# Score matmuls on 64-row halves of the array, keys stored once, and the PSUM banks dealt out anew, in a kernel of attention, experts and MLP

## The chip, the cores and the metric

The kernel runs as one program on one core of a Trainium2 chip. The metric is the device time of one execution in microseconds (us). Engines are named as in the profile: PE (TensorE matmuls), PEld (its weight loads), DVE (VectorE), ACT (ScalarE), POOL (GpSimd), SP (SyncE, which issues most of the DMAs; its queue is SPq).

## The reference, cut to what matters

Three stages follow each other: masked attention, a top-1 mixture of experts, and a two-layer MLP. The change touches the attention alone.

```python
def _attn_ref(q, k, v):                 # 4 batches, 8 heads, 576 positions, 64 per head, float32
    ...
    scores = scale * np.matmul(q, k.transpose(0, 1, 3, 2))
    mask_local = (rel >= 0) & (rel < stride)                      # stride 32, heads 0 to 3
    mask_strided = (rel >= 0) & (pos[None, :] % stride == pos[:, None] % stride)   # heads 4 to 7
    scores = np.where(masks, scores, -1e9)
    attn = np.exp(scores - max); attn = attn / (sum + 1e-09)
    return np.matmul(attn, v)
    ...
x = _moe_ref(attn_out as 2304 x 512, ...)     # skip gate, 8 experts, 512 -> 1024 -> 512
return _moe2_ref(x, ...)                      # 512 -> 2048 -> 512
```

## The kernel before

Every engine has its own instruction stream, written out by hand; semaphores alone tie the streams together. The attention does one batch after another. A batch has 11 groups: 6 local ones (heads 0 to 3, 96 queries against 128 keys) and 5 strided ones (heads 4 to 7; 126 queries against 126 keys in groups 6 to 9, 72 against 72 in group 10). A group always holds four heads.

- Queries and keys come in by DMA, are put in order (DVE for the first batch, POOL and ACT later) and are transposed by PE in 16 chunks per batch (`chunk`, L1299, into two banks). Chunk copies bring them to `qt` and `kt`: chunks 9 and 11 on DVE (L987), all others on ACT (L784). `qt` holds two heads one above the other on 128 partitions. `kt` holds each head on its own, with the other 64 partitions zero, so a key chunk takes two copies of 64 partitions. The zeros are written by two memsets on DVE at the start (L971, L978).
- `scores(b, g)` on PE (L1312, L1321): one bf16 matmul puts the mask into the bank for all four heads, then four float32 matmuls with 128 contraction rows add the scores. The trace shows each float32 matmul as two instructions, so four heads are 8. Scores have two banks in turn.
- `scores_less_max` on DVE: row maximum (`mx`, L994), then subtraction into `sc` (L1001). `exps` on ACT (L791). `probs(b, g)` on PE transposes the four heads (L1333); ACT copies the result to `pt` (L800). `values(b, g)` on PE multiplies with `vs` (L1346). `normalised` on DVE adds 1e-9 (`den`, L1010), inverts (L1014) and multiplies into `xo` (L1021). Probabilities and values have two banks each, so group g waits for the reader of group g - 2.
- In step s PE does: chunks of this or the next batch, `scores(s)`, `probs(s-2)`, `values(s-3)`. DVE does in step s, interleaved: `mx(s)`, `den(s-3)`, `sc(s)`, reciprocal, `xo(s-3)`. At the turn of a batch (`head`) the last groups of one batch are done between chunks 8 to 11 and groups 0 and 1 of the next.
- SP waits for each `xo`, stores it (`x_store`, L380), and issues the loads of the next batch behind it: one DMA for a local group's values (L390), four for a strided group's (L395), and q and k of the batch after the next (L403). `xo` has six buffers, so `xo` of local group g waits until the store of strided group g + 6 of the batch before has landed.
- After the last `xo` PE goes on with transposes for the router (L1419, L1426, L1436), then experts (L1481, L1497) and MLP (L1568, L1587).

## Time and profile before

| | us |
|---|---|
| median of 3 runs | 777.68 |
| lowest, highest | 777.25, 777.89 |
| profiled execution, whole time | 777.04 |
| its span | 775.0 |
| busy in the span: PE, PEld | 715.4 (92%), 663.4 (86%) |
| busy in the span: DVE, ACT, POOL | 276.1 (36%), 262.1 (34%), 183.9 (24%) |

The span is what the profiler saw between first and last instruction; 2.0 us lie around it. Busy times of PE are those of pipelined matmuls, so they say that work was there, not that the array was full. In timelines a row gives the start, the duration of all instructions of the row, the engine, the line, the operation, what it writes and reads, how many there are, and in brackets how long the engine was idle before and what ended that. The attention takes about the first 152 us of the span.

### The profile page before, as it was taken

The numbers are of one execution on the slowest core, as the hardware profiler recorded it, in microseconds if no ns is written. First come the engines' busy times: TensorE is split into PE (matmuls) and PEld (weight loads), VectorE is DVE, ScalarE is ACT, GpSimd is POOL, SyncE is SP. The second block draws the span as 40 slices with busy tenths as digits, with TensorE's granted clock in tenths as the row PEclk, the third lists the DMA queues.
The fourth block names the chain that finished last, engine by engine and source line by source line (L and its number), as shares of the span: only waits on it lengthen the run. The fifth ranks groups of instructions, "written<-read, shape, count | busy, mean of one in ns | idle before, by whom it ended". The sixth has DMA issues, their size and how long they took to land.

```text
span 775.0 us, 12847 instructions
## 1 busy us (share of the span) xinstructions
PE 715.4 (92%) x4627; PEld 663.4 (86%) x4627; DVE 276.1 (36%) x577; ACT 262.1 (34%) x522; POOL 183.9 (24%) x185
## 2 busy tenths in 40 slices
PE   2989989991999999998999999999999999999994
PEld 2888878871999999997898999999998989899993
DVE  4667757757000000004323242333224333323221
ACT  4687776550111221113222222222222232223221
POOL 2120100103786667533000500230050013001001
PEclk9999999995899999999999999999999999999997
DMA  8483745788799999953000300120030012001001
GB/s 175 111 185 99 189 125 168 235 266 197 221 316 329 316 301 315 328 167 100 1 1 1 122 1 1 41 82 1 0 120 1 0 41 81 0 0 41 1 1 41
DMA packets 72920, 91.46 MB, mean 118 GB/s; under 512 B 26704, under 2 KB 47728, under 8 KB 72881
## 3 DMA queue, kind: packets, MB, share of 16 engines
q1 hardware_dynamic: 63537, 65.35, 29.5%
q0 software_dynamic: 8288, 25.57, 11.6%
q8 instruction: 24, 0.39, 0.2%
q10 hardware_dynamic: 1056, 0.02, 0.1%
q14 instruction: 15, 0.12, 0.0%
HBM read 73.91 MB, written 17.01 MB: 117 GB/s over the span
## 4 chain that ended last, share of the span: by engine, by line
PE 79%; SPq 6%; ACT 4%; DVE 4%; issue 3%; DMA 3%; another core or an unknown queue 2%; POOLq 0%; POOL 0%; ACTq 0%; DVEq 0%
PE psum L1568 26%; PE psum L1587 26%; PE psum L1481 9%; PE psum L1497 8%; SPq L395 4%; ACT kt L784 2%; PE psum L1321 2%; PE psum L1346 1%; DMA wg<-in_moe_w_skip_dram 1%; PE psum L1419 1%; SPq L380 1%; PE psum L1436 1%; PE psum L1507 1%; PE psum L1299 1%
## 5 line engine op out<-in xcount | busy, mean ns | idle before, releaser
L1568 PE MATMUL psum<-x2h,wih 128*128 128x384 f32 x384 | 130.6, 340 | 1.9 <-DVE x2l L1241 1.9
L1259 DVE SCALAR_TENSOR_TENSOR g_act<-g_raw 128x384 f32<-128x384 f32 x96 | 53.6, 558 | 219.3 <-ACT g_raw L947 205.5
L1568 PE MATMUL psum<-x2h,wil 128*128 128x384 f32 x384 | 129.5, 337 | 0.0
L1568 PE MATMUL psum<-x2l,wih 128*128 128x384 f32 x384 | 129.0, 336 | 0.0
L947 ACT ACTIVATE g_raw<-psum 128x384 f32<-128x384 f32 x96 | 47.2, 492 | 235.2 <-PE psum L1568 226.9
L1587 PE MATMUL psum<-woh,g_l 128*128 128x512 f32 x288 | 114.0, 396 | 0.0
L1587 PE MATMUL psum<-wol,g_h 128*128 128x512 f32 x288 | 113.7, 395 | 0.0
L1587 PE MATMUL psum<-woh,g_h 128*128 128x512 f32 x288 | 112.1, 389 | 0.7 <-DVE g_l L1263 0.7
L745 POOL DMA_INDIRECT out_dram<-o_sb,idxo x18 | 18.9, 1050 | 337.8 <-ACT o_sb L942 334.1
L1481 PE MATMUL psum<-xt,wring 128*128 128x160 f32 x512 | 81.2, 306 | 0.7 <-ACT xt L873 0.6
L1497 PE MATMUL psum<-hp,wring 128*128 128x160 f32 x512 | 77.4, 299 | 0.0
L1568 PEld LDWEIGHTS psum<-x2h,wih 128*128 128x128 f32 x384 | 72.2, 188 | 5.7 <-DVE x2l L1241 2.1
L1481 PEld LDWEIGHTS psum<-xt,wring 128*128 128x128 f32 x512 | 74.3, 195 | 1.2 <-ACT xt L873 0.8
L1568 PEld LDWEIGHTS psum<-x2l,wih 128*128 128x128 f32 x384 | 72.1, 188 | 3.4
L1263 DVE TENSOR_TENSOR g_l<-g_act,g_h 128x384 fp32r<-128x384 f32 x96 | 53.7, 559 | 56.9 <-ACT g_h L952 55.7
L1497 PEld LDWEIGHTS psum<-hp,wring 128*128 128x128 f32 x512 | 72.1, 190 | 0.0
L1568 PEld LDWEIGHTS psum<-x2h,wil 128*128 128x128 f32 x384 | 72.0, 188 | 0.0
L952 ACT ACTIVATE g_h<-g_act 128x384 fp32r<-128x384 f32 x96 | 50.4, 525 | 60.1 <-DVE g_act L1259 58.9
L1587 PEld LDWEIGHTS psum<-woh,g_l 128*128 128x128 f32 x288 | 54.0, 187 | 11.5
L1587 PEld LDWEIGHTS psum<-woh,g_h 128*128 128x128 f32 x288 | 54.1, 188 | 10.0 <-issue 0.7
L1587 PEld LDWEIGHTS psum<-wol,g_h 128*128 128x128 f32 x288 | 54.0, 188 | 9.1
L893 ACT ACTIVATE hp<-psum 128x160 f32<-128x160 f32 x64 | 19.4, 304 | 100.9 <-PE psum L1481 95.9
(173 smaller groups left out, 896.0 us busy)
## 6 DMA issues: line engine op xcount, KB each, us to landing
wring<-in_moe_w_dram SPq DMA_DIRECT2D x64, 512.0 KB, 8.5
y_rows<-zrow SPq DMA_DIRECT2D x1, 4800.0 KB
q_st<-in_q_dram SPq DMA_DIRECT2D x8, 576.0 KB
k_st<-in_k_dram SPq DMA_DIRECT2D x8, 576.0 KB
x_sb<-x_rows SPq DMA_DIRECT2D x4, 1024.0 KB, 5.9
stage<-in_moe_w_in_dram POOLq DMA_DIRECT2D x4, 1024.0 KB, 8.4
stage<-in_moe_w_out_dram POOLq DMA_DIRECT2D x4, 1024.0 KB, 9.8
vs<-in_v_dram SPq DMA_DIRECT2D x20, 128.0 KB, 7.0
```

Source lines behind the costliest of these rows:

```text
L395: eng.dma_start(vs[0:G["m"], g, h, 0:DH], src).then_inc(s_v[g], 16)
L745: pool.indirect_dma_start(out=out, out_offset=bass.IndirectOffsetOnAxis(ap=idxo[:, j:j + 1].bitcast(U32), axis=0), in_=o_sb[:, j, :], in_o ...
L784: last = act.activation(dst, src, ACT.Copy)
L893: act.activation(hp[:, f % 4, :], bank[f % 2][:, 0:TILE], ACT.Relu).then_inc(s_hp, 1)
L947: act.activation(g_raw[:, f % 2, :], bank[f % 2][:, 0:MT * P], ACT.Copy).then_inc(s_mr, 1)
L952: act.activation(g_h[:, f % 2, :], g_act[:, f % 2, :], ACT.Copy).then_inc(s_mh, 1)
L1259: dve.scalar_tensor_tensor(out=g_act[:, f % 2, :], in0=g_raw[:, f % 2, :], scalar=LEAK, in1=g_raw[:, f % 2, :], op0=ALU.mult, op1=ALU.max) ...
L1263: dve.tensor_tensor(g_l[:, f % 2, :], g_act[:, f % 2, :], g_h[:, f % 2, :].bitcast(F32), ALU.subtract).then_inc(s_ml, 1)
L1481: last = pe.matmul(bank[f % 2][:, 0:TILE], wring[:, 2 * u_, w_], xt[:, T.par, c, :], start=(c == 0), stop=(c == KD - 1))
L1497: last = pe.matmul(Y[:, c, 0:TILE], wring[:, 2 * u_ + 1, w_], hp[:, f % 4, :], start=(f == 0), stop=(f == FC - 1))
L1568: last = pe.matmul(bank[f % 2][:, 0:MT * P], wt[:, c, f * P:(f + 1) * P], xp[:, T.par, c, :], start=(c == 0 and n == 0), stop=(c == KD - 1 ...
L1587: last = pe.matmul(bank[4 + j][:, :], gt[:, f % 2, j * P:(j + 1) * P], wt[:, f // 4, w_], start=(f == 0 and n == 0), stop=(f == FC2 - 1 an ...
```

## The change

The keys get the layout of the queries: `kt` has two heads one above the other, and no zeros beside them. A key chunk is one copy of 128 partitions. The four score matmuls of a group contract 64 rows each: even heads on partitions 0 to 63, odd heads on 64 to 127. The built program gives them 64x128 tiles of the array, at row 0 and at row 64; every matmul around them (mask, transposes, values) has a 128x128 tile. The even heads go to one bank, the odd heads to the bank behind it, so a group of scores takes two banks (2 and 3, or 4 and 5), and the mask is added by two matmuls of half the width. Probabilities are left with bank 6 and values with bank 7: `probs` of group g now waits for ACT's copy of group g - 1, and `values` of group g for `xo` of group g - 1. Heads 1 and 2 change places in `sc` and `pt`. The two large memsets of `kt` become one of 64 columns per partition; POOL and SP are as before.

```diff
-    kt = at(a, "kt", [P, 2, 4, STRIDE + S])
+    kt = at(a, "kt", [P, 4, STRIDE + S])
...
-        SCO = [bank[i].rearrange("m (h w) -> m h w", h=4) for i in (2, 3)]
-        PTP = [bank[i][:, :].rearrange("m (h w) -> m h w", h=4) for i in (4, 5)]
-        OP = [bank[i][:, 0:4 * (DH + 1)].rearrange("m (h d) -> m h d", h=4) for i in (6, 7)]
+        SCO = [psum[:, 512 * i:512 * i + 1024].rearrange("m (o r) -> m o r", o=2)[:, :, 0:2 * P].rearrange(
+            "m o (i w) -> m o i w", i=2) for i in (2, 4)]
+        PTP = bank[6][:, :].rearrange("m (h w) -> m h w", h=4)
+        OP = bank[7][:, 0:4 * (DH + 1)].rearrange("m (h d) -> m h d", h=4)
...
-                for dst, src in chunk_copies(n):
-                    last = act.activation(dst, src, ACT.Copy)
-                last.then_inc(s_tqa, 1)
+                dst, src = chunk_copies(n)
+                act.activation(dst, src, ACT.Copy).then_inc(s_tqa, 1)
...
-            dve.memset(kt[:, :, 0:2, :], 0.0).then_inc(s_vz, 1)
+            dve.memset(kt[:, 0:2, 0:STRIDE], 0.0).then_inc(s_vz, 1)
...
-                if hs == 0:
-                    dve.memset(kt[:, :, 2:4, :], 0.0).then_inc(s_vz, 1)
...
-                pe.matmul(bk, identb[0:m_n, 0:m_n], maskb[0:m_n, kind:kind + 1, 0:w_n].to_broadcast([m_n, 4, w_n]), start=True, stop=False)
+                for o in range(2):
+                    pe.matmul(bk[:, o, :, :], identb[0:m_n, 0:m_n],
+                              maskb[0:m_n, kind:kind + 1, 0:w_n].to_broadcast([m_n, 2, w_n]),
+                              start=True, stop=False)
...
-                    last = pe.matmul(bk[:, h, :], qt[:, pr, qs], kt[:, h % 2, pr, ks],
-                                     start=False, stop=(h == 3))
+                    rows = slice(DH * (h % 2), DH * (h % 2) + DH)
+                    last = pe.matmul(bk[:, h % 2, h // 2, :], qt[rows, pr, qs], kt[rows, pr, ks],
+                                     start=False, stop=(h >= 2))
...
             def probs(b, g):
...
-                if g >= 2:
-                    pe.wait_ge(s_pte, NG * b + g - 1)
-                elif not (isinstance(b, int) and b == 0) and g == 0:
+                if g >= 1:
+                    pe.wait_ge(s_pte, NG * b + g)
+                elif not (isinstance(b, int) and b == 0):
                     pe.wait_ge(s_pte, NG * b)
...
             def values(b, g):
...
-                if g >= 2:
-                    pe.wait_ge(s_xo, NG * b + g - 1)
-                elif not (isinstance(b, int) and b == 0) and g == 0:
+                if g >= 1:
+                    pe.wait_ge(s_xo, NG * b + g)
+                elif not (isinstance(b, int) and b == 0):
                     pe.wait_ge(s_xo, NG * b)
```

At the turn of a batch PE's stream reads as follows before the change (transposes of group 10's probabilities, then scores of groups 0 and 1 of the next batch with the values of groups 9 and 10 between; a row is one or more matmuls, the shape that of the output, "waits" the semaphores in front).

```order
L1333 MATMUL psum<-ident,sc 72x72 x3
L1309 REGISTER_ALU [waits s_tqa]
L1312 MATMUL psum<-maskb,identb 96x512 [waits s_sub]
L1321 MATMUL psum<-kt,qt 96x128 x4
L1346 MATMUL psum<-vs,pt 126x65 [waits s_xo,s_v9,s_pte]
L1346 MATMUL psum<-vs,pt 126x65 x3
L1312 MATMUL psum<-maskb,identb 96x512
L1321 MATMUL psum<-kt,qt 96x128 x4
L1346 MATMUL psum<-vs,pt 72x65 [waits s_xo,s_v10,s_pte]
L1346 MATMUL psum<-vs,pt 72x65 x3
```

The same place of PE's stream with the change (lines stand eight or four numbers lower, or a few more).

```order
L1329 MATMUL psum<-ident,sc 72x72 x3
L1301 REGISTER_ALU [waits s_tqa]
L1305 MATMUL psum<-maskb,identb 96x256 [waits s_sub]
L1305 MATMUL psum<-maskb,identb 96x256
L1317 MATMUL psum<-kt,qt 96x128 x4
L1342 MATMUL psum<-vs,pt 126x65 [waits s_xo,s_v9,s_pte]
L1342 MATMUL psum<-vs,pt 126x65 x3
L1305 MATMUL psum<-maskb,identb 96x256 x2
L1317 MATMUL psum<-kt,qt 96x128 x4
L1342 MATMUL psum<-vs,pt 72x65 [waits s_xo,s_v10,s_pte]
L1342 MATMUL psum<-vs,pt 72x65 x3
```

No block has moved; the mask is two matmuls, and the wait on `s_xo` in front of each block of values is now for the group just before it, where it was for the one before that.

ACT's stream at the start of the program before the change (chunk copies 0 to 8 and 10).

```order
L784 ACTIVATE qt<-psum 128x4x72 x2
L784 ACTIVATE kt<-psum 64x4x72 x4
L784 ACTIVATE qt<-psum 128x4x72 x2
L784 ACTIVATE kt<-psum 64x4x72 x4
L784 ACTIVATE qt<-psum 128x72x4
L784 ACTIVATE kt<-psum 64x72x4 x2
```

And with the change.

```order
L781 ACTIVATE qt<-psum 128x4x72 x2
L781 ACTIVATE kt<-psum 128x4x72 x2
L781 ACTIVATE qt<-psum 128x4x72 x2
L781 ACTIVATE kt<-psum 128x4x72 x2
L781 ACTIVATE qt<-psum 128x72x4
L781 ACTIVATE kt<-psum 128x72x4
```

Half of the key copies are gone, and each of the others covers 128 partitions.

## Rows read from the trace of the kernel before

**Rows 1.** Chain that ended last, 100 to 240 us: start, duration, what.
```profile
100.46 5.55 DMA x_rows<-xo
...
151.80 0.43 DVE xo L1021
152.27 3.34 PE psum L1419 x16
```

**Rows 2.** Timeline of ACT, steps 8 and 9 of the first batch.
```profile
43.09 2.80 ACT L784 ACTIVATE kt<-psum 64x288 f32<-64x288 f32 x4
45.91 0.59 ACT L800 ACTIVATE pt<-psum 126x504 f32<-126x504 f32 x1
...
47.86 1.20 ACT L784 ACTIVATE qt<-psum 128x288 f32<-128x288 f32 x2
48.85 0.63 ACT L800 ACTIVATE pt<-psum 126x504 f32<-126x504 f32 x1
```

**Rows 3.** Timeline of SP's DMA issues.
```profile
17.00 17.22 SPq L395 DMA_DIRECT2D vs<-in_v_dram  x20
...
83.48 1.25 SPq L380 DMA_DIRECT2D x_rows<-xo  x1
...
100.46 0.86 SPq L380 DMA_DIRECT2D x_rows<-xo  x1
```

**Rows 4.** Timeline of DVE, turn from batch 1 to 2, and group 3 of batch 2.
```profile
91.94 0.42 DVE L1021 TENSOR_TENSOR xo<-psum,den 126x256 f32<-126x256 f32 x1
...
93.14 0.69 DVE L994 TENSOR_REDUCE mx<-psum 96x4 f32<-96x512 f32 x1
...
106.24 0.42 DVE L1021 TENSOR_TENSOR xo<-psum,den 96x256 f32<-96x256 f32 x1 [2.80 <-DMA x_rows<-xo]
...
116.83 0.43 DVE L1021 TENSOR_TENSOR xo<-psum,den 126x256 f32<-126x256 f32 x1
```

**Rows 5.** Timeline of PE in the last batch.
```profile
139.10 1.04 PE L1321 MATMUL psum<-kt,qt 128*126 128x126 f32 x8
139.97 0.49 PE L1333 MATMUL psum<-ident,sc 96*128 96x96 f32 x4
140.31 0.82 PE L1346 MATMUL psum<-vs,pt 128*96 128x65 f32 x8
...
142.49 0.82 PE L1346 MATMUL psum<-vs,pt 128*96 128x65 f32 x8
...
144.66 0.99 PE L1346 MATMUL psum<-vs,pt 126*126 126x65 f32 x8
```

**Rows 6.** Timeline of DVE in the last batch.
```profile
141.16 0.16 DVE L1010 TENSOR_SCALAR den<-psum 96x4 f32<-96x4 f32 x1 [0.19 <-PE psum L1346]
...
142.04 0.42 DVE L1021 TENSOR_TENSOR xo<-psum,den 96x256 f32<-96x256 f32 x1
...
145.69 0.16 DVE L1010 TENSOR_SCALAR den<-psum 126x4 f32<-126x4 f32 x1 [0.47 <-PE psum L1346]
...
146.58 0.42 DVE L1021 TENSOR_TENSOR xo<-psum,den 126x256 f32<-126x256 f32 x1
...
150.66 0.16 DVE L1010 TENSOR_SCALAR den<-psum 126x4 f32<-126x4 f32 x1 [0.85 <-PE psum L1346]
...
151.07 0.42 DVE L1021 TENSOR_TENSOR xo<-psum,den 126x256 f32<-126x256 f32 x1
```

**Rows 7.** Stretches: length, busy time and count per engine, PE's granted clock, DMA.
```profile
108.20:111.70 3.50, 1.40 (x16) 1.11 (x16) 2.23 (x6) 3.43 (x6) 0.00 (x0) 1.00 0.28 63
111.70:115.10 3.40, 3.40 (x18) 3.32 (x17) 0.68 (x1) 3.06 (x6) 0.00 (x0) 0.50 0.88 213
...
122.00:125.40 3.40, 3.40 (x21) 3.26 (x19) 2.11 (x5) 1.71 (x3) 0.00 (x0) 0.51 0.73 190
```

**Rows 8.** Timeline of PE in the router: 128-row tiles, then tiles of 32 rows.
```profile
158.47 1.03 PE L1419 MATMUL psum<-ident,x_sb 128*128 128x128 f32 x8
159.43 0.29 PE L1426 MATMUL psum<-ident,lt 18*128 18x18 f32 x2
```

More of the change, by code:

```diff
@@ L328, in chunk_copies @@
             pr, kind, hf = CH[n]
-            made = []
-            for h in range(1 + kind):
-                rows = slice(DH * h, DH * h + DH) if kind else slice(0, P)
-                t = kt[rows, h, pr, :] if kind else qt[rows, pr, :]
-                src = TQ[n % 2][rows]
-                if pr < 2:
-                    lo = STRIDE if kind else 0
-                    v_ = t[:, lo:lo + S].rearrange("d (p c) -> d c p", c=8)[:, 4 * hf:4 * hf + 4, :]
-                else:
-                    v_ = t[:, 0:S].rearrange("d (r c j) -> d c j r", r=4, c=8, j=STEPS)
-                    v_ = v_[:, 4 * hf:4 * hf + 4, :, :]
-                    src = src.rearrange("d c (j r) -> d c j r", r=4)
-                made.append((v_, src))
-            return made
+            t = kt[:, pr, :] if kind else qt[:, pr, :]
+            src = TQ[n % 2]
+            if pr < 2:
+                lo = STRIDE if kind else 0
+                v_ = t[:, lo:lo + S].rearrange("d (p c) -> d c p", c=8)[:, 4 * hf:4 * hf + 4, :]
+            else:
+                v_ = t[:, 0:S].rearrange("d (r c j) -> d c j r", r=4, c=8, j=STEPS)
+                v_ = v_[:, 4 * hf:4 * hf + 4, :, :]
+                src = src.rearrange("d c (j r) -> d c j r", r=4)
+            return v_, src
         def half_load(eng, e_, n):
@@ L837, in _ @@
                 chunk(0, n)
-            act.wait_ge(s_vz, 4)
             head(0)
@@ L976, in _ @@
                     dve.tensor_copy(to, what).then_inc(s_in[hs], 1)
[L977 to L979 removed]
+            dve.wait_ge(s_vz, 3)
             dve.wait_ge(s_wgh, 1)
@@ L985, in chunk @@
                 dve.wait_ge(s_tq, len(CH) * b + n + 1)
-                for dst, src in chunk_copies(n):
-                    last = dve.tensor_copy(dst, src)
-                last.then_inc(s_tqv, 1)
+                dst, src = chunk_copies(n)
+                dve.tensor_copy(dst, src).then_inc(s_tqv, 1)
             def scores_less_max(b, g):
                 G = GROUPS[g]
-                bk = SCO[g % 2][0:G["m"], :, 0:G["w"]]
+                bk = SCO[g % 2][0:G["m"], :, :, 0:G["w"]]
+                mx_ = mx[0:G["m"], g % 2, :].rearrange("m (o i) -> m o i", o=2)
                 dve.wait_ge(s_s, NG * b + g + 1)
-                dve.reduce_max(mx[0:G["m"], g % 2, :], bk, AX.X).then_inc(s_mx, 1)
+                dve.reduce_max(mx_, bk, AX.X).then_inc(s_mx, 1)
                 yield
@@ L1009, in normalised @@
                 dve.wait_ge(s_pv, NG * b + o + 1)
-                dve.tensor_scalar(den[0:O["m"], o % 2, 0, :], OP[o % 2][0:O["m"], :, DH],
+                dve.tensor_scalar(den[0:O["m"], o % 2, 0, :], OP[0:O["m"], :, DH],
                                   1e-9, None, ALU.add).then_inc(s_dn, 1)
@@ L1327, in probs @@
                 pe.wait_ge(s_exp, NG * b + g + 1)
-                if g >= 2:
-                    pe.wait_ge(s_pte, NG * b + g - 1)
-                elif not (isinstance(b, int) and b == 0) and g == 0:
+                if g >= 1:
+                    pe.wait_ge(s_pte, NG * b + g)
+                elif not (isinstance(b, int) and b == 0):
                     pe.wait_ge(s_pte, NG * b)
                 for h in range(4):
-                    last = pe.transpose(PTP[g % 2][0:G["w"], h, 0:G["m"]],
+                    last = pe.transpose(PTP[0:G["w"], h, 0:G["m"]],
                                         sc[0:G["m"], g % 2, h, 0:G["w"]], ident[0:G["m"], 0:G["m"]])
```

14 lines of the change are left out of this document (6 added, 8 removed).

## The prediction

> **What bounds the kernel now.** I read the chain that ended last first. It goes through the attention to the last `xo` of the last batch, and PE starts the router 0.05 us behind it [rows 1]. From there on PE's own work carries the chain, in code that the change doesn't touch. So whatever the attention gains or loses at its end arrives at the end of the kernel one to one, and the question is where the last `xo` lands, now at 152.22 us.
>
> Then I read the timelines of the four engines, batch by batch, and found three regimes.
>
> In the first three batches two things pace the work in turn. In steps 8 and 10 it is ACT, whose key copies PE and then DVE wait for: four copies of 64 partitions take 43.09 to 45.91, 2.82 us [rows 2]. Around the turn of a batch it is SP: it needs 17 us from the store of group 6 to that of group 9 (83.48 to 100.46) [rows 3], the store lands 5.55 us later [rows 1], and only then does DVE go on with `xo` of group 3 of the next batch, after 2.80 us of waiting [rows 4].
>
> In the last batch no loads are left, and PE and DVE go in step: the blocks of values start 2.18 us apart (140.31, 142.49) [rows 5], and each starts within 0.1 us of the end of the `xo` before it (142.04 + 0.42 = 142.46) [rows 6]. That closeness is what matters for this change, since it makes that very `xo` the thing to wait for.
>
> Last, the clock: PE ran at 0.50 in two stretches of 3.4 us, the first of them right behind one in which it was busy for 1.40 of 3.50 us [rows 7].
>
> **The change part by part.**
>
> *One copy for a key chunk.* A pair of query chunks costs ACT 0.99 us until its next instruction (47.86 to 48.85), a pair of key chunks 2.82 [rows 2]: copies of 64 partitions take 0.70 each one after the other, those of 128 overlap. I take the new key copies to behave as the query copies: 1.8 us less per pair, twice in each of the three batches with a next one (steps 8 and 10), 0.9 for chunk 10. That is about 4.5 us per batch off ACT where it is waited for, 13 in all, if nothing else were late. But SP is next. From the store of group 6 to `xo` of group 3 of the next batch SP and the landing need 22.8 us (83.48 to 106.24) [rows 3, 4]; from there to `xo` of group 6 it was 10.6 (106.66 to 117.26) [rows 4], with one pair of key copies in it. So a batch can't get below about 32 where it now takes 33.8 (83.48 to 117.26): 1.8 us at most. The first batch has a limit of its own: SP is issuing values until 34.22 [rows 3], and the next queries go out only behind them; what is saved before that is waited for again. I put the gain of the first three batches at 3 us before losses.
>
> *The memsets* lie before the first chunk copies, beside DMA waits: nothing.
>
> *The wait for `xo` of the group before.* In a step of the last batch with local values the new circle is: values (140.31 to `den` at 141.16, 0.85), `den` to the end of `xo` (141.16 to 142.46, 1.30) [rows 5, 6], and some 0.05 to restart: 2.20 where it is 2.18. Six such steps: +0.1 to +0.5, I take 0.4. With strided values: 144.66 to 145.69 is 1.03, 145.69 to 147.00 is 1.31 [rows 5, 6], so 2.39 with the restart. The end of the batch is where it bites. Now PE does the values of groups 8, 9 and 10 ahead of DVE; then each must wait for the `xo` before. Without a subtraction between, `den` to the end of `xo` is 0.83 (150.66 to 151.49) [rows 6]. Group 6: 2.39; group 7, with a narrower subtraction, some 2.16; groups 8 and 9: 1.03 + 0.83 + 0.05 = 1.91 each; group 10, 72 wide, about 1.59. Sum 9.96, against 7.56 now (144.66 to 152.22) [rows 1, 5]: **+2.4 us**.
>
> *The same wait at the turn of a batch.* PE does the values of group 10 and then chunk 12 and the scores of group 2. DVE needs 0.78 us now from the end of `xo` of group 9 (92.36) to `mx` of group 2 (93.14) [rows 4]. Then PE first starts group 10's values after that `xo`: about 0.5 for them, 0.25 for the chunk, 1.1 for mask and scores (0.87 [rows 5] and the mask), 0.2 until DVE sees it, 2.1 in all: +1.3. Behind PE here stand the scores, so DVE and ACT wait as well. Before the last batch this counts: **+1.2**. At the two turns before, SP's wait takes most of it in; I put +1.5 there.
>
> *One bank for probabilities.* ACT's copy of the group before is due before the values in any case; nothing in a step, and up to 0.3 in all.
>
> *The score matmuls.* A block of 8 takes 0.87 us (139.10 to 139.97) [rows 5]. Worst, the halves don't overlap and the change of tile costs: the router changes from 128-row to 32-row tiles, and the 8 transposes before it take 0.96 us until the next starts (158.47 to 159.43) [rows 8] at the same 0.109 a piece, so 0.09 more. Two changes a group would be +0.18 on 0.87. Best, the halves overlap fully: 0.44, with the changes 0.62, that is -0.25. Of this little shows, since in most steps PE would then wait for `xo`: over the first three batches -1 to +2, in the last 0 to +1. I take +1 and 0: weight loads, one for each of the 8, have to go through as well, and I see no row with halves in use.
> The Trainium skill says that changing the tiling mode drains TensorE (TensorEngine Tiling (Array Packing), Key Properties). The 0.09 us of the router agrees, if that is the drain; by the rule the cost would be of that sort, twice a group.
>
> *Two banks, other shapes, on DVE:* as many elements as before: nothing, at worst 0.02 for each of 88 instructions, partly hidden.
>
> **The sum.** First three batches -3 + 1.5 + 1 = -0.5, turn +1.2, last batch +0.4 + 2.4: +3.5. The clock I add for itself. Two slow stretches stand in this trace, at most 1.7 us each. PE has more short waits then, so I expect one more than now on average, but PE is also less often what is waited for: +0.6, with -3 and +4 as ends. Together **+4.1 us**. The profiled execution took 777.04, so 781.1; from the median, 777.68, it is **781.8 us**. A measurement tells some 0.2%, 1.6 us, from no change.
>
> **The rivals.**
>
> *A, much slower (0.20).* The halves don't overlap, tiles cost 0.18 a group, and PE's waits pull the clock down more often. 44 groups by 0.18 is 8 us, half of it seen, and two more slow stretches of 1.7: +3.5 + 3 + 3.4, about 787. For it: the idle stretch before the slow one [rows 7]. Against: DVE's 2.80 us of waiting before it [rows 4] passed at full clock, and PE's new waits are spread, about 1 us or less each but at the turns.
>
> *B, no difference (0.17).* The early gain is larger or SP's chain shifts, and the tail's 2.4 is compensated: 776.1 to 779.2. For it: of 13 us off ACT I only let 3 through.
>
> *C, faster by the key copies (0.13).* SP's issues go quicker when stores come evenly, and the slow stretches stay away as PE is less held up by ACT. Half of the 13 us comes through, less the tail and the turn, less 2 us of clock: 777.7 - 6.5 + 4 - 2 = 773.2. It decides in favour if SP's way from group 6 to group 9 falls below some 15 us. Against: that way is back-to-back issuing.
>
> *D, faster by PE (0.05).* Halved blocks are what counts: 44 blocks by 0.43 is up to 18 us, 759 at best; with waits as they are, not over half of it, 770. Against: in the last batch DVE's part of the circle is 1.30 of 2.18 us [rows 6].
> The Trainium skill stands behind D: matmuls in distinct row groups run concurrently, starting some 4 ns apart (TensorE: Matmul & The Clock Gate, Part 3). No row here shows it.
>
> *That the change doesn't do what it says* (halves one after the other) is in A.
>
> **Chances.** The forecast's own case, 779.3 to 784.5, has 0.45. Slower by over 0.2%: 0.45 + 0.20 = 0.65; within: 0.17; faster: 0.13 + 0.05 = 0.18. The range leaves out D, the better half of C and the end of A: 775.0 to 787.0.
>
> **What would show it.** In the changed kernel's last batch, blocks of values start at the end of the `xo` before them, and from group 6's values to the last `xo` it takes about 10 us. At the turn PE is idle for some 2 us before group 10's values. Key copies take about 0.5 us each with the next behind. DVE's wait for the store before group 3's `xo` is still there. A block of scores takes between 0.55 and 1.05 us until the transposes. I am wrong if the last batch isn't longer, if DVE no longer waits for stores (then C), or if the attention ends within 1.6 us of 152.2.

## The result, and the profile after

The changed kernel is slower by 6%: 830.73 us (median of 4 runs, 822.24 to 838.18) against 777.78 us (4 runs, 777.25 to 780.22), ratio 1.0619, 95% interval 1.0575 to 1.0662. Forecast were 781.8 us and a range up to 787.0. The direction was right, the size missed by 49 us. The ratios in this document leave out one run of the changed kernel (838.18 us) and one of e3 (847.23 us), each over 1.5% above the fastest run of its kernel.

| | before | after |
|---|---|---|
| profiled execution, us | 777.04 | 822.24 |
| span, us | 775.0 | 820.1 |
| router starts, us | 152.3 | 198.1 |
| experts start, us | 196.0 | 241.1 |
| MLP starts, us | 354.8 | 400.2 |
| of the time until the router, PE's clock at its low level (1.2 GHz), us | 33.2 | 160.5 |

The starts are those of PE's first instruction of each stage. The profiled execution of the changed kernel is the fastest of its four, so it shows 45 of the median's 53 us. This whole loss lies ahead of the router; behind it nothing has changed by more than a microsecond. In the chain that ended last (start, duration, what), the router's first transposes, which stood at 152.27 [rows 1], now stand at 198.00, and the pieces ahead of them are PE's own, where they were DVE's and a store's:

```profile
165.54 1.23 PE psum L1342 x8
...
169.61 1.23 PE psum L1342 x8
...
198.00 3.64 PE psum L1415 x16
```

A step (values to values, L1342) takes 4.07 us here. Why, a table of stretches says (stretch and its length, busy time and count of PE, PEld, DVE, ACT, POOL, PE's granted clock, DMA):

```profile
102.60:116.10 13.50, 11.00 (x119) 9.32 (x117) 9.69 (x25) 8.57 (x16) 3.73 (x2) 1.00 0.45 111
116.30:146.80 30.50, 30.50 (x196) 26.05 (x196) 13.78 (x35) 13.04 (x23) 1.89 (x1) 0.50 0.44 114
147.00:160.50 13.50, 11.20 (x124) 9.77 (x124) 8.73 (x24) 8.19 (x16) 0.00 (x0) 1.00 0.41 109
160.60:184.40 23.80, 23.80 (x149) 19.89 (x149) 12.21 (x30) 8.91 (x16) 0.00 (x0) 0.50 0.40 113
```

PE is at the low level for 30.5 and 23.8 us at a stretch, and in them it is never idle. In the stretches at the high level it waits for a fifth of the time. Before the change the low level came for 3.4 us at a time [rows 7], behind a first stretch that lasted until 26.4 us. In the changed kernel that first stretch lasts until 102.5 us. The clock is recorded only where it changes, so the profile's clock column reads 1.00 there; the durations tell. A timeline of PE (start, duration, what, how many) at 30 us has the same long blocks as one at 162 us, and one at 111 us, at the high level, has short ones:

```profile
31.16 1.17 PE L1317 MATMUL psum<-kt,qt 64*96 64x128 f32 x8
32.27 0.90 PE L1329 MATMUL psum<-ident,sc 96*128 96x96 f32 x4
32.96 1.44 PE L1342 MATMUL psum<-vs,pt 128*96 128x65 f32 x8
34.20 0.68 PE L1291 MATMUL psum<-ident,k_in 72*128 72x72 f32 x4
...
111.29 0.38 PE L1305 MATMUL psum<-maskb,identb 96*96 96x256 bf16 x2
111.60 0.68 PE L1317 MATMUL psum<-kt,qt 64*96 64x128 f32 x8
112.21 1.09 PE L1342 MATMUL psum<-vs,pt 126*126 126x65 f32 x8
...
116.28 1.19 PE L1342 MATMUL psum<-vs,pt 72*72 72x65 f32 x8 [2.15 <-DVE xo L1013]
```

So there are two things to see. At the high level the change does what it says: scores take 0.61 us (111.60 to 112.21) where they took 0.87 [rows 5], the two halves do overlap. And at the low level they take 1.11 (31.16 to 32.27). That is less than full rows take at the same level (1.70, from 112.02 to 113.72 in the kernel before), but more than the 0.87 at which most of them ran before. PE is at the low level for 127 us more than before.

The rest of the schedule went much as forecast. At the turn PE waits 2.15 us for `xo` before group 10's values (last row above). A pair of key copies on ACT is now like a pair of query copies, 1.20 us, where it was 2.80 [rows 2]; this is ACT's timeline:

```profile
95.32 1.19 ACT L781 ACTIVATE qt<-psum 128x288 f32<-128x288 f32 x2
...
98.97 1.20 ACT L781 ACTIVATE kt<-psum 128x288 f32<-128x288 f32 x2
```

In the last batch (PE, from 184.4 at the high level, low again from 194.7) each block of values from group 7 on waits for the `xo` before it:

```profile
186.80 1.06 PE L1342 MATMUL psum<-vs,pt 126*126 126x65 f32 x8
...
189.35 1.06 PE L1342 MATMUL psum<-vs,pt 126*126 126x65 f32 x8 [0.37 <-DVE xo L1013]
...
191.68 1.06 PE L1342 MATMUL psum<-vs,pt 126*126 126x65 f32 x8 [0.83 <-DVE xo L1013]
...
193.77 1.11 PE L1342 MATMUL psum<-vs,pt 126*126 126x65 f32 x8 [0.77 <-DVE xo L1013]
...
195.89 1.19 PE L1342 MATMUL psum<-vs,pt 72*72 72x65 f32 x8 [1.02 <-DVE xo L1013]
```

On DVE the last `xo` begins at 197.53 and ends at 197.95 (before: 151.07 [rows 6]):

```profile
197.53 0.42 DVE L1013 TENSOR_TENSOR xo<-psum,den 72x256 f32<-72x256 f32 x1
```

### The profile page after: what moved, and what is told of

It is laid out like the page before. It is cut to its first block, busy times and chain, and to the rows that moved or that the text cites. A ratio compares the mean times of both kernels' runs of the same rounds, so it can differ in the third digit from the quotient of the medians.

```text
span 820.1 us, 12905 instructions
## 1 busy us (share of the span) xinstructions
PE 764.7 (93%) x4671; PEld 694.3 (85%) x4671; DVE 271.0 (33%) x572; ACT 244.7 (30%) x494; POOL 183.5 (22%) x185
## 4 chain that ended last, share of the span: by engine, by line
PE 89%; DVE 3%; DMA 2%; issue 2%; another core or an unknown queue 1%; ACT 1%; POOL 0%; POOLq 0%; ACTq 0%; DVEq 0%
PE psum L1564 24%; PE psum L1583 24%; PE psum L1477 8%; PE psum L1493 8%; PE psum L1342 6%; PE psum L1317 5%; PE psum L1329 4%; PE psum L1291 3%; PE psum L1305 2%; DMA wg<-in_moe_w_skip_dram 1%; PE psum L1415 1%; PE psum L1432 1%; PE psum L1503 1%; PE psum L1546 1%
## 5 line engine op out<-in xcount | busy, mean ns | idle before, releaser
L1342 PE MATMUL psum<-vs,pt 128*96 128x65 f32 (+2 forms) x352 | 58.2, 333 | 9.9 <-DVE xo L1013 9.9
L1342 PEld LDWEIGHTS psum<-vs,pt 128*96 128x96 f32 (+2 forms) x352 | 55.7, 252 | 12.6 <-issue 11.3
```

The lines of the kernel that those rows point to most:

```text
L1342: last = pe.matmul(OP[0:G["m"], h, :], pt[0:G["w"], g % 2, h % 2 * 2 + h // 2, 0:G["m"]], vs[0:G["w"], g, h, :], start=True, stop=True)
```

## The experiments

After the result there were two theories of the clock. **W**: PE's new waits for `xo` pull the clock down, as the prediction had it. **H**: score matmuls on half of the array's rows do. Each kernel below is compared by where its router starts, since what lies behind is the same in length, and by the time that PE's clock was low until then; from e9 on, by the block that was put in. In e1, e4, e5 and e6 the scores are other numbers, so tokens fall to other experts, and the whole time then isn't comparable where the experts got more work (576 instructions in place of 512 in e1, e5 and e6). Whole times are medians of 4 runs (e8: 12), and each ratio is to runs of the kernel before that were made beside them (medians 778.61 for e1 to e4, 779.13 for e5 to e8). e9 to e15 were run once each, beside single runs of the kernel before of 778.09 (e9 to e11) and 782.62 us (e12 to e15).

| kernel | router starts, us | clock low until then, us | whole, us | ratio to before, 95% |
|---|---|---|---|---|
| before | 152.3 | 33.2 | 777.78 | |
| after | 198.1 | 160.5 | 830.73 | 1.0575 to 1.0662 |
| e1, full rows | 157.0 | 37.5 | 809.12 | experts differ |
| e2, banks only | 164.9 | 42.0 | 788.23 | 1.0084 to 1.0183 |
| e3, a filler | 184.6 | 112.9 | 811.19 | 1.0348 to 1.0448 |
| e4, one half | 255.0 | 255.0 | 880.08 | 1.1266 to 1.1345 |
| e5, tile changes | 160.6 | 34.4 | 814.71 | experts differ |
| e6, key copies only | 153.4 | 37.3 | 806.39 | experts differ |
| e7, two fillers | 186.2 | 104.2 | 817.26 | 1.0455 to 1.0543 |
| e8, bridge | 152.3 | 36.2 | 777.75 | 0.9964 to 1.0007 |

### e1: the changed kernel with full rows

```diff
-                    rows = slice(DH * (h % 2), DH * (h % 2) + DH)
+                    rows = slice(0, P)
```

> The changed kernel, but each score matmul contracts all 128 rows (two heads' products summed, so the scores are other numbers, and the experts may get another share of tokens; what counts is when the router starts). Banks, waits, key copies as changed; only the 64-row tiles are gone. Theory H (the halves keep PE at 1.2 GHz): PE is at full clock from about 26 us on, scores of 8 take 0.87 us, router starts at 153 to 158 us instead of 198, whole time 778 to 788. Theory W (PE's waits on the single banks keep the clock down): clock stays down for most of the attention, router starts after 185, whole time over 810.

The router starts at 157.0, 4.7 us later than before, and the clock is low for 37.5 us, 4.3 more than before. All of the changed kernel's waits are there, with all of its banks and copies. So W falls as the cause of the long stretches, and H stands: half rows are worth 41.1 of the 45.8 us. The waits at the turns do still go ahead of low stretches in e1: two such waits end at 59.80 and 93.89 us, and the clock falls at 61.5 and 95.7. But it is back after 3.4 us each time, and behind the third wait, which ends at 127.83, it doesn't fall at all. PE's timeline in a step of e1, with the long streams back:

```profile
101.88 0.86 PE L1342 MATMUL psum<-vs,pt 128*96 128x65 f32 x8
102.58 0.42 PE L1291 MATMUL psum<-ident,k_in 72*128 72x72 f32 x4
102.83 0.38 PE L1305 MATMUL psum<-maskb,identb 96*96 96x256 bf16 x2
103.06 1.04 PE L1317 MATMUL psum<-kt,qt 128*96 128x128 f32 x8
103.93 0.50 PE L1329 MATMUL psum<-ident,sc 96*128 96x96 f32 x4
104.26 0.83 PE L1342 MATMUL psum<-vs,pt 128*96 128x65 f32 x8
```

This step takes 2.38 us (101.88 to 104.26) for the same blocks that took 4.07 above.

### e2: the banks alone

The kernel before with the changed banks and waits; keys and the 128 contraction rows as before.

```diff
-        SCO = [bank[i].rearrange("m (h w) -> m h w", h=4) for i in (2, 3)]
-        PTP = [bank[i][:, :].rearrange("m (h w) -> m h w", h=4) for i in (4, 5)]
-        OP = [bank[i][:, 0:4 * (DH + 1)].rearrange("m (h d) -> m h d", h=4) for i in (6, 7)]
+        SCO = [psum[:, 512 * i:512 * i + 1024].rearrange("m (o r) -> m o r", o=2)[:, :, 0:2 * P].rearrange(
+            "m o (i w) -> m o i w", i=2) for i in (2, 4)]
+        PTP = bank[6][:, :].rearrange("m (h w) -> m h w", h=4)
+        OP = bank[7][:, 0:4 * (DH + 1)].rearrange("m (h d) -> m h d", h=4)
...
-                if g >= 2:
-                    pe.wait_ge(s_xo, NG * b + g - 1)
+                if g >= 1:
+                    pe.wait_ge(s_xo, NG * b + g)
```

> The kernel before with the banks dealt out as in the change (two banks per group of scores, mask in two matmuls, one bank for probabilities, one for values) and nothing else: keys with zeros, 128 rows, two copies per key chunk. The right result. Theory H: full clock as before, 2 us idle before group 10's values at each turn, the last batch some 3 us longer: 781 to 788. Theory W: half clock for most of the attention, over 810.

788.23 us, 1.3% slower than before, with the router at 164.9: the deal of banks costs 12.6 us. Up to 4.4 of them (half of 8.8 us more at the low level, were PE never idle in it) are the clock's. The forecast was 781 to 788, so this lies at its upper end. The turn shows as forecast: PE waits 2.13 us before group 10's values, once in each of the three turns.

```profile
63.05 0.70 PE L1350 MATMUL psum<-vs,pt 72*72 72x65 f32 x8 [2.13 <-DVE xo L1022]
```

Against e1 this has only the double key copies on top, and it is 7.9 us later. So with these banks the single key copies are worth some 6 to 8 us (2.3 at most of the 7.9 are clock).

### e3 and e7: the changed kernel with work added for TensorE

e3 puts one bf16 matmul of 256 columns over all rows ahead of each group's mask, into a part of the bank that nobody reads; e7 puts two there.

```diff
+                pe.matmul(FIL[g % 2][0:m_n, :], identb[0:m_n, 0:m_n],
+                          maskb[0:m_n, 0:2, :].rearrange("m a b -> m (a b)"), start=True, stop=True)
```

> The changed kernel with one more bf16 matmul per group ahead of the mask, 96 or 126 rows by 256 columns, into the unused half of the first score bank: 44 matmuls of 0.21 us at the low clock, 0.11 at the high one, 5 to 9 us of added PE work. Both theories: more columns keep PE's clock up for more of the attention, so the kernel gets faster although it does more, 790 to 815; if the clock isn't a matter of how much PE streams, 835 to 840.

> The changed kernel with two added bf16 matmuls per group ahead of the mask (e3 had one), 96 or 126 full rows by 256 columns each, into the unused halves of both score banks. If full rows at work are what the clock goes by, it is high for more of the attention than in e3: router starts at 160 to 178, whole time 785 to 805, although PE does 9 to 18 us more than in the changed kernel. If e3's gain was chance: 811 or more, as each filler costs.

The changed kernel gets faster by doing more: 811.19 with one filler a group, 1.0348 to 1.0448 of before's time, where it had 1.0575 to 1.0662. One of e3's four runs is an exception, at 847.23; e7's four, from 810.74 to 819.89, all lie below the fastest of the changed kernel. The low time falls from 160.5 to 112.9 us. W says nothing of that. The second filler gives only 8.7 us less at the low level and costs more than that is worth (the router starts at 186.2, 1.6 us later), so e7's expectation was wrong. One filler brings the router 13.5 us forward, of 45.8 lost, and the second nothing more, so adding work isn't a way back to the kernel before.

### e4: all scores on rows 0 to 63

```diff
-                    rows = slice(DH * (h % 2), DH * (h % 2) + DH)
+                    rows = slice(0, DH)
```

> The changed kernel with all four score matmuls on rows 0 to 63 (odd heads get the even heads' scores, so the numbers are others and the experts' shares may be too; what counts is when the router starts). Same tile changes, same banks and waits, but no two matmuls can overlap, so a block of 8 streams for 0.87 us at full clock instead of 0.6. Theory H in the form 'overlapped halves stream for less time': clock rises early as before, router starts at 155 to 162. Theory H in the form 'only half the rows work': clock stays low, the block takes 1.7 us at 1.2 GHz, router starts after 200. Theory W: low clock too, after 195.

Without overlap the clock never comes up in the attention: the first time is at 257.7 us, 2.7 us into the router. The scores take 1.95 us in a group (135.00 to 136.95), more than the 1.70 that full rows took at the low level:

```profile
134.44 0.63 PE L1305 MATMUL psum<-maskb,identb 96*96 96x256 bf16 x2
135.00 2.02 PE L1317 MATMUL psum<-kt,qt 64*96 64x128 f32 x8
136.95 1.97 PE L1342 MATMUL psum<-vs,pt 126*126 126x65 f32 x8
```

So it isn't the overlap as such that holds the clock down, and without it the kernel is at its worst, 880.08 us.

### e5: changes of tile alone

e1 (full rows) with two matmuls of 8 columns and 64 rows, one on each half, ahead of each group's mask.

```diff
+                    half = slice(DH * o, DH * o + DH)
+                    pe.matmul(FIL[g % 2][o][0:m_n, 0:8], identb[half, 0:m_n], identb[half, 0:8],
+                              start=True, stop=True)
```

> As e1 (128 rows in the score matmuls, two heads' products summed, so other numbers and another share of tokens per expert; the router's start counts), and ahead of each group's mask two bf16 matmuls of 64 rows and 8 columns, one at row 0 and one at row 64, into unused columns of the two score banks: per group one change to 64-row tiles and one back, as in the change, but hardly any work on halves. If it is the changes of tile that keep the clock down: low clock for most of the attention, router starts after 180. If it is that the scores' columns only work half of the rows: clock as in e1, router starts at 157 plus 44 groups by 0.1 to 0.3 where PE is waited for, 158 to 166.

The router starts at 160.6, 3.6 us after e1's: 0.08 us for each of 44 groups, the two small matmuls included. The clock is low for 34.4 us, no more than in e1, so changing the tile leaves the clock alone. The 0.08 us is what arrives at the router; 3.1 us less at the low level hide up to another 1.5 us in all. In a step itself it costs more (PE's timeline):

```profile
102.77 0.42 PE L1292 MATMUL psum<-ident,k_in 72*128 72x72 f32 x4
103.11 0.21 PE L1307 MATMUL psum<-identb 64*96 64x8 bf16 x2
103.25 0.42 PE L1310 MATMUL psum<-maskb,identb 96*96 96x256 bf16 x2
```

The first half-row matmul starts 0.34 us after the chunk transposes (102.77 to 103.11), where the mask of e1 starts 0.25 after them (102.58 to 102.83): 0.09 for the change, as the prediction read it from the router [rows 8]. The step takes 2.60 us (values at 102.11 and 104.71) for e1's 2.38, so both changes with the two small matmuls come to 0.22, near the prediction's 0.18 for a group.

### e6: single key copies alone

The kernel before, with the keys stored once and copied once; scores contract 128 rows, so each head's scores are the sum over a pair of heads.

```diff
-    kt = at(a, "kt", [P, 2, 4, STRIDE + S])
+    kt = at(a, "kt", [P, 4, STRIDE + S])
...
-                    last = pe.matmul(bk[:, h, :], qt[:, pr, qs], kt[:, h % 2, pr, ks],
+                    last = pe.matmul(bk[:, h, :], qt[:, pr, qs], kt[:, pr, ks],
```

> The kernel before with one copy for a key chunk and keys stored once, and nothing else: banks and waits as before, 128 rows per score matmul (two heads' products summed, so other numbers and another share of tokens per expert; the router's start counts). What the key copies bring alone. The prediction let 3 of 13 us come through since SP's issues and landings are next: router starts at 146 to 151, with DVE still waiting 1 to 4 us for stores before xo of group 3. If SP isn't the limit: 138 to 143.

A miss: the router starts at 153.4, 1.1 us later than before, though the key copies keep ACT busy for 17.5 us where it was 37.5 (the prediction priced 13 us of that as waited for). Up to 2.1 us of the difference is the clock's (4.1 us more at the low level). DVE's waits (who waited for whom: us in total, times, longest) tell where the gain went. In the kernel before DVE waited 4.9 us for stores, here 19.8:

```profile
DVE xo L1021 <- DMA x_rows<-xo: 4.9, 4, 2.8
```

```profile
DVE xo L1012 <- DMA x_rows<-xo: 19.8, 9, 5.5
```

Of the 13 us not 3 came through, but 1 at most.

### e8: a bridge for the clock in the kernel before

In before PE's clock is at the low level from 176.6 to 200.5 us, across the gap between router and experts. e8 fills some of that gap with 14 matmuls of 512 columns whose results nobody reads.

```diff
+            for _ in range(14):
+                pe.matmul(bank[3][:, :].rearrange("p (a b) -> p a b", a=4), onesb[:, :],
+                          tri[:, :].unsqueeze(1).to_broadcast([P, 4, P]), start=True, stop=True)
```

> The kernel before with 14 dummy bf16 matmuls of 512 columns on PE after the router's last matmuls, while PE waits for the plan and the gathered rows (186 to 194 us), into a bank that nobody reads. PE is at 1.2 GHz from 176.6 to 200.5 us there, and its first 24 expert instructions take 5.72 us where 3.3 is their time at full clock. If work alone brings the clock back: high from about 192 us on, 2 to 4 us less, 774 to 776. If not: within 1 us of before, or later by what the dummies hold up.

Ratio 0.9985, 0.9964 to 1.0007: no difference, where 2 to 4 us less were forecast. The clock came up at 191.9 us, and PE then waited 1.90 us for the gathered rows; from 195.3 to 202.1 it was low again, just where the experts start:

```profile
188.13 5.04 PE L1459 MATMUL psum<-tri,onesb 128*128 128x512 bf16 x14
195.08 1.16 PE L1467 MATMUL psum<-ident,xg 80*128 80x80 f32 x8 [1.90 <-DMA xg<-x_rows,tok_idx]
196.87 6.07 PE L1484 MATMUL psum<-xt,wring 128*128 128x160 f32 x24 [0.63 <-ACT xt L873]
```

But the place serves as a test bench: the clock is low when it begins, PE has no other work, and a block put there shows whether such work brings the clock up.

### e9 to e11: full rows, half rows, pairs of halves

Blocks of float32 matmuls at that place in the kernel before, each 96 columns by 128: 60 over all rows (e9), 60 over rows 0 to 63 (e10), 120 on the two halves in turn (e11).

```diff
+            pe.wait_ge(s_w[0], 16)
+            for _ in range(60):
+                pe.matmul(bank[3][0:96, 0:P], wring[:, 0, 0:96], wring[:, 0, P:2 * P], start=True, stop=True)
```

> A probe of the clock alone, in the kernel before: between the router's last product and the experts, where before's clock is at its low level (from 176.6 us to 200.5 us) and TensorE waits, 60 fp32 products over all 128 rows (out 96x128) are issued one behind the other. Theory H (TensorE's clock stays low where only half of the array's rows work at a time): full rows bring the clock up inside the block, so its products get about twice as fast before it ends, and the block takes between 13 us (all at the high level) and 26 us (all at the low one), about 17. Theory B (the clock follows only how busy TensorE is): the same. The block is the control for the next two. The time of the whole grows by up to 20 us, since part of the block lies in a wait.

> The same block of 60 fp32 products at the same place, but each contracts 64 rows (rows 0 to 63 only); the output keeps its 96x128. TensorE is exactly as busy as in the control. Theory H: the clock stays at its low level to the block's end, about 26 us with no faster product in it. Theory B: the clock rises as in the control and the block takes about 17 us.

> The same place, 120 fp32 products of 64 rows, turn and turn about on rows 0 to 63 and rows 64 to 127, into two banks: the form of the changed kernel's scores, alone. Overlapped pairs should cost what one full-row product costs, so the block takes what the control's 60 take if the clock does the same. Theory H in its strict form (each instruction of half rows counts as half, overlap or no): low to the end, about 26 us. Theory H2 (two halves at work together count as full rows, so that what keeps the clock low in the changed kernel is the rest of the group, its transposes and values, beside scores that overlap only in part): the clock rises inside the block and it takes about 17 us, as the control.

| block | starts | clock comes up | block ends | whole, us |
|---|---|---|---|---|
| e9, full rows x60 | 187.9 | 190.2 | 202.1 | 787.83 |
| e10, one half x60 | 189.3 | not in it (222.2, in the experts) | 215.1 | 802.30 |
| e11, halves in turn x120 | 188.5 | 192.3 | 203.7 | 787.29 |
| e12, values x160 | 187.9 | not in it (246.1) | 239.2 | 822.00 |
| e13, transposes x160 | 187.2 | 190.1 | 201.9 | 783.22 |
| e14, eight groups as before | 190.9 | 194.3 | 211.4 | 793.96 |
| e15, eight groups as after | 188.4 | not in it (228.2) | 221.2 | 804.73 |

The same columns of the same length, from an engine that is busy without a gap, bring the clock up in 2.3 us over all rows and not in 25.8 us over half of them. These are the stretch from 195 to 201 us in e9, e10 and e11 (PE is the first pair; then clock):

```profile
195.00:201.00 6.00, 6.00 (x58) 6.00 (x57) 0.00 (x0) 0.00 (x0) 0.00 (x0) 1.00 0.43 158
```

```profile
195.00:201.00 6.00, 6.00 (x30) 6.00 (x30) 0.00 (x0) 0.00 (x0) 0.00 (x0) 0.50 0.63 196
```

```profile
195.00:201.00 6.00, 6.00 (x114) 6.00 (x112) 0.00 (x0) 0.00 (x0) 0.00 (x0) 1.00 0.52 175
```

H is shown, but only in its mild form: e11's pairs of halves bring the clock up like full rows, and twice as many go through in the same time (114 instructions against 58). The halves overlap fully. That left a hole in the explanation, for the changed kernel's halves are paired in the same way. (All of these blocks start at the low level, so they show which work brings the clock up, and not when it falls.)

The Trainium skill says that the gate is set by how busy TensorE has been (TensorE: Matmul & The Clock Gate, Part 1). e10 and the 30.5 us without an idle moment in the table of stretches above speak against it, if busy is what the profile calls busy.

### e12 to e15: what else is in a group

The same place; in e12 160 matmuls of the form of the values, in e13 160 transposes of the form of the probabilities:

```diff
+            for i in range(160):
+                pe.matmul(bank[3 + 2 * (i % 2)][0:96, 0:65], wring[:, 0, 0:96], wring[:, 0, P:P + 65],
+                          start=True, stop=True)
```

```diff
+            for i in range(160):
+                pe.transpose(bank[3 + 2 * (i % 2)][0:96, 0:96], wring[0:96, 0, 0:96], ident[0:96, 0:96])
```

In e14 and e15 eight groups of the kernel before and of the changed one, without a wait between blocks (four chunk transposes, mask, scores, four transposes, four values). They differ in this:

```diff
-                pe.matmul(bank[3].rearrange("m (a w) -> m a w", a=4), identb[:, :],
...
-                    pe.matmul(bank[3][:, h * P:h * P + P], wring[:, 0, 0:P], wring[:, 0, P:2 * P],
-                              start=False, stop=(h == 3))
+                for o in range(2):
+                    pe.matmul(bank[3 + 3 * o][:, 0:2 * P].rearrange("m (a w) -> m a w", a=2), identb[:, :],
...
+                    lo = DH * (h % 2)
+                    pe.matmul(bank[3 + 3 * (h % 2)][:, h // 2 * P:h // 2 * P + P], wring[lo:lo + DH, 0, 0:P],
+                              wring[lo:lo + DH, 0, P:2 * P], start=False, stop=(h >= 2))
```

> The probe's place as in e9_probe_full, with 160 products of the form of the values: all 128 rows, a stationary operand of 96 columns, only 65 columns streamed. Question: e11_probe_pairs showed that overlapped halves bring the clock up, so they alone don't explain why the changed kernel's clock stays low while TensorE is never idle. Theory S (the clock follows how much of the array streams columns: short streams behind a weight load count for less than their busy time): the clock stays low through the block, or comes up much later than 2.3 us into it; at the low level one product takes about 0.31 us (changed kernel: 1.23 for four), so 49 us if low to the end. Theory B (busy time alone counts): up after 2 to 4 us as in the control, and about 27 us.

> The probe's place, 160 transposes of the form of the probabilities (96 by 96, fp32). At the low level four take 0.69 us in the changed kernel, at the high one 0.33: 28 us if the clock stays low, about 15 if it comes up after 2 to 4 us. Theory S: low to the end or up late. A third, T (transposes as such don't count, products do): low here and high in e12_probe_values. Theory B: up early.

> The probe's place, with eight groups of TensorE's work in the form of the kernel before, back to back and waiting for nobody: four chunk transposes, one mask of 512 columns, four scores over 128 rows, four transposes of probabilities, four values. By the rows at the low level a group takes about 5.1 us, so 41 us if low to the end and about 22 if the clock comes up in the first group. In the kernel before the clock comes up in just such work, at 26.4 us. Theories S and B both: it comes up in the block; S lets it be later than the control's 2.3 us.

> The probe's place, with the same eight groups in the changed kernel's form: two masks of 256 columns into two banks and four scores of 64 rows, halves turn and turn about; the rest as in e14_probe_groups_before. A group takes about 4.6 us at the low level: 36.5 us if low to the end, about 20 if the clock comes up in the first group. Theory S: TensorE is as busy as in the probe with the groups of before, but a smaller part of it streams full rows, so the clock stays low through the block or comes up much later. Theory E (the work isn't the cause; what holds the clock down in the changed kernel comes from its surroundings, its waits or its history): it comes up as with the groups of before.

The groups of before bring the clock up in 3.4 us, those of the changed kernel not in 32.8, with nothing to wait for in either. Group by group in the timelines of PE, first e14:

```profile
199.63 0.42 PE L1461 MATMUL psum<-ident,wring 72*128 72x72 f32 x4
199.89 0.38 PE L1463 MATMUL psum<-identb 128*128 128x512 bf16 x1
200.11 1.05 PE L1466 MATMUL psum<-wring 128*128 128x128 f32 x8
201.00 0.49 PE L1469 MATMUL psum<-ident,wring 96*96 96x96 f32 x4
201.33 0.82 PE L1471 MATMUL psum<-wring 128*96 128x65 f32 x8
201.98 0.42 PE L1461 MATMUL psum<-ident,wring 72*128 72x72 f32 x4
```

and e15:

```profile
200.72 0.68 PE L1461 MATMUL psum<-ident,wring 72*128 72x72 f32 x4
201.20 0.63 PE L1464 MATMUL psum<-identb 128*128 128x256 bf16 x2
201.76 1.23 PE L1468 MATMUL psum<-wring 64*128 64x128 f32 x8
202.92 0.87 PE L1471 MATMUL psum<-ident,wring 96*96 96x96 f32 x4
203.59 1.43 PE L1473 MATMUL psum<-wring 128*96 128x65 f32 x8
204.81 0.68 PE L1461 MATMUL psum<-ident,wring 72*128 72x72 f32 x4
```

A group takes 2.35 us in e14 (199.63 to 201.98) and 4.09 in e15, which is the 4.07 of the changed kernel's chain. Theory E, that its surroundings hold the clock down, falls: the composition of the group is enough to leave it low.

e12 says what is in that composition. 160 matmuls of 65 columns over all rows keep PE busy for 51.2 us and don't bring the clock up:

```profile
195.00:201.00 6.00, 6.00 (x40) 6.00 (x40) 0.00 (x0) 0.00 (x0) 0.00 (x0) 0.50 0.37 145
```

An instruction of 65 columns takes 0.15 us here (6.00 / 40), one of 128 columns in e10 0.20 (6.00 / 30): half the columns in three quarters of the time. An estimate from these two: if the longer one streams for all of its 0.20 us, the shorter one does so for 0.10 of its 0.15. Values, one full block in every group, are work that doesn't bring the clock up by itself, in both kernels alike. Before the change the scores stood beside them with eight instructions of 128 full rows by 128 columns. With the halves paired, the same scores are through in half the instructions' worth of full rows, and what is left of a group is mostly short streams. That half-row blocks and short-stream blocks leave the clock low, and that the mix of the changed group does, is shown (e10, e12, e15, a run each). That the scores on full rows made up for the rest before the change is argued from e9 and e14. What the chip counts, no run here shows.

e13 was open to both sides: the transposes, of 96 columns and 96 rows, bring the clock up in 3.0 us (187.16 to 190.13). The Trainium skill says that transposes don't engage the high level (TensorE: Matmul & The Clock Gate, Part 4). For float32 transposes of this shape e13 shows that they do.

## Why the prediction was wrong

**The clock** is the term that failed. The prediction set +0.6 us, from -3 to +4, and rival A's price for it was two more slow stretches of 1.7 us. It came to some 41 us: 198.1 in the changed kernel against 157.0 in e1. The error was in what it was argued from. The row with PE busy for 1.40 of 3.50 us before a slow stretch [rows 7] was taken for a sign that idle time brings the clock down, so only PE's new waits were priced. It also counted two slow stretches of 3.4 us, where the kernel before is at the low level for 33.2 us ahead of the router: the first 26.4 us, in which the clock has yet to come up, were not seen. The change halved the rows of the longest streams in each group, and that was counted as a saving alone. The size holds together: 123 us more at the low level than in e1 is 30 steps of 4.07 us, and each would lose 1.7 against e1's 2.38; that is 51, of which 41 arrived. Part of the difference is that in e1 a step with a wait in it is longer than 2.38, while a slow step has none to lose: PE is busy in e1 for 46.08 of the 50.00 us from 100 to 150, which makes 2.58 a step (an estimate) and a loss of 45.

**Rival A** had the sign and not the mechanism. It put halves that don't overlap, tile changes and waits together. The halves overlap: 0.61 us for 0.87, inside the forecast's 0.55 to 1.05 (1.11 at the low level, outside it). Tile changes cost the 0.2 us a group that it set, but 3.6 us of that arrived (e5). Waits move the clock little (e1, 37.5 us low; e5, 34.4).

**Everything but the clock** was forecast at +3.5 us and is +4.7 in e1, with 4.3 us more at the low level in it. But that is partly luck, as e2 and e6 show:

- *Banks and waits*: forecast +1.5, +1.2, +0.4 and +2.4, 5.5 together; e2 shows 12.6 us, at least 8.2 without the clock. The turn was read right (2.15 and 2.13 us for "some 2"). The tail was mis-sized: from group 6's values to the last `xo` the forecast was 9.96 us, measured are 11.15 (186.80 to 197.95). It is no matter of the clock: e1, high until 153.7, has 11.10 (145.78 to 156.88). Groups 6 to 9 take 2.55, 2.33, 2.09 and 2.12 where it said 2.39, 2.16, 1.91 and 1.91: 0.2 us too little for each, of which some 0.1 is PE's start behind `xo` (0.15, from 189.20 to 189.35, for the 0.05 set) and 0.07 DVE's start behind PE (1.10 for 1.03). Group 10, at the low level, takes 2.06 for 1.59. The rest of e2's cost wasn't taken apart.
- *Key copies*: forecast -3 in the old deal; e6 shows at most -1, and DVE waits 15 us more for stores. That SP is next was the right reason in the old deal, with too small a weight. In the new deal it isn't: DVE waits for no store in the attention of the changed kernel, of e1 or of e2, though the prediction looked for that wait as one of its signs. So nothing there takes the gain in, and the copies are worth 6 to 8 us (e2 against e1). In e2 PE waits for key copies three or four times a batch (0.45 us before 36.94, 0.61 before 46.31, 0.94 before 53.34), in e1 not once. That the single bank for the probabilities adds to this is argued, not tested.
- *Score matmuls*: +1 us in the sum, at the high level; the block is 0.26 us shorter, with the tile changes in it. e1 has no half rows, so their gain at the high level has no run of its own.

**Rival D**, that halved blocks are what counts, had part of the blocks right (0.61 us, not 0.44), and what it gained is more than lost by the time at the low level. **Rival B**, no difference, falls with the result. **Rival C** falls with e6.

**What stays open**: why the changed kernel's clock comes up in three batches and not in the first. The rises are at 102.5, 146.9 and 184.4 us, each in or just behind the step with the first probabilities of a strided group: 2.4, 3.7 and 0.7 us behind the first transposes of 126 columns of its batch (PE, at 100.06, 143.21 and 183.67). In two of the three, eight chunk transposes stand ahead of them:

```profile
97.40 1.16 PE L1291 MATMUL psum<-ident,k_in 72*128 72x72 f32 x8
...
100.06 1.10 PE L1329 MATMUL psum<-ident,sc 126*126 126x126 f32 x4
```

No rise falls into steps with four or no chunk transposes and local groups alone. That fits e13, in which transposes bring the clock up; but in the first batch the same steps (from 49.15) go by at the low level. The clock falls at 116.1 and 160.5, each time at the turn of a batch where PE has been idle for 2.15 us, and then stays low for 30.7 and 23.9 us. Half rows with the waits of the kernel before had no run, so it isn't shown whether the clock, once up, would stay up without the waits. The four runs of the changed kernel are 16 us apart (822.24 to 838.18), those of before 3, and their mean recorded clocks differ (0.943, 0.975, 0.928 and 0.900 in the order 822.24, 838.18, 832.29, 829.17), so the rises come at other places from run to run. The mean counts nothing ahead of the first record (e4 has 0.982 at 880.08 us), so the run of 838.18 was probably low for nearly all of its attention; only the execution of 822.24 was profiled. No kernel of this study beats the kernel before; its deal of banks and its full rows of zeros are the better choice.

## What to carry to other kernels

Before cutting the contraction of the longest matmuls, or pairing them on row tiles, ask what else keeps TensorE's clock up around them. If the rest is short streams (65 columns here), the zeros in the full-row matmuls may be what pays for the clock: 0.26 us saved per group turned into 1.7 lost. And a block of the candidate's instructions, put without waits where the clock is low and TensorE has nothing else to do, gives a first answer in one run before the kernel is rebuilt.

## What the runs showed of the hardware

- A TensorE that is busy for 100% of the time can stay at 1.2 GHz: 51.2 us in e12, 25.8 in e10, 32.8 in e15, 30.5 in the changed kernel.
- A block of matmuls on one half of the rows didn't bring the clock up in 25.8 us (e10), nor did the attention with its scores on one half (e4, low until 257.7 us); pairs on both halves do in 3.8 us (e11), and go through at twice the rate: 114 instructions in 6.00 us against 58 of full rows.
- Float32 transposes of 96 by 96 bring it up in 3.0 us (e13).
- Going to half-row tiles and back, with two matmuls of 8 columns, makes a step 0.22 us longer (e5: 2.60 for 2.38 us); 3.6 us over 44 groups arrived at the router.
- Two ACT copies of 128 partitions take 1.20 us, four of 64 partitions with the same number of elements in all take 2.80 [rows 2].
